# Attention and two MLPs on one core: the product on the swapped probabilities moved back in the first step of each chunk

## The edit

In the first step of a chunk (`n % TILES == 0`) the product of `m_hi` with the swapped probabilities, and the wait for the two transfers ahead of it, stand behind the first three products for the output. It is the last of the three products of tile `n` in half 0; it follows six other products of half 0. The other steps keep their order. Code between the two places is in the listing above.

```diff
@@ two_steps
                 h1_half(n, 0, m_lo, probs_t, False, False)
                 if followed:
                     h2_half(n2 - 1, 1, w_in2_hi, y_lo, False, False)
-                await_swapped(n)
-                h1_half(n, 0, m_hi, probs_s, False, True).then_inc(h1_ready, 1)
+                late = n % TILES == 0
+                if not late:
+                    await_swapped(n)
+                    h1_half(n, 0, m_hi, probs_s, False, True).then_inc(h1_ready, 1)
                 if followed:
                     h2_half(n2 - 1, 1, w_in2_lo, y_hi, False, True).then_inc(h2_ready, 1)
@@
                 if followed:
                     y_half(m - 1, 1, w_out1_hi, g1_lo, stop=True).then_inc(g1_used, 1)
+
+                if late:
+                    await_swapped(n)
+                    h1_half(n, 0, m_hi, probs_s, False, True).then_inc(h1_ready, 1)
 
                 if m2 >= 0:
                     pe.wait_ge(g2_split, m2 + 2)
```

## The computation

```python
a2k = softmax(scale * agents @ k.T)          # 49 agents, 12480 tokens, width 128
agent_v = a2k @ v
q2a = softmax(scale * q @ agents.T)
x = q2a @ agent_v                            # 12480 x 128
h = x @ w_in1                                # 128 -> 2048
g = where(h >= 1, h, where(h <= -1, 0, (h + 1)**2 / 4))
y = g @ w_out1                               # 2048 -> 128
h = y @ w_in2
g = s * maximum(h, 0)**2 + b
out = g @ w_out2
```

## Baseline

| What | Value |
|---|---|
| Profiled execution, its own time | 1084.27 us |
| Span | 1082.2 us |
| TensorE (PE) busy | 1054.1 us, 97% |
| ScalarE (ACT) busy | 935.3 us, 86% |
| VectorE (DVE) busy | 891.6 us, 82% |
| GpSimd (POOL) busy | 832.1 us, 77% |
| Chain that ended last | PE 47%, ACT 18%, DVE 16%, issue 9%, DMA 7% |
| DMA of `sb_probs_s` in that chain | 7% |

### Profiler output for the unedited kernel

The page is one execution under the profiler, slowest core; times in us unless marked ns, Lnnn a source line. Parts: engine busy times, 40 slices in busy tenths (PEclk is TensorE's granted clock), DMA queues, the critical chain, the costliest instruction groups (busy, mean ns, idle before and its releaser), DMA issues.

```text
span 1082.2 us, 25245 instructions
## 1 busy us (share of the span) xinstructions
PE 1054.1 (97%) x9355; PEld 947.6 (88%) x9355; DVE 891.6 (82%) x1461; ACT 935.3 (86%) x1748; POOL 832.1 (77%) x1222
## 2 busy tenths in 40 slices
PE   8898999999999999999999999999999999999998
PEld 7776989989889988889889989989989989889987
DVE  4788888888888888888888888888888888888876
ACT  3387898998998998998998898898898898898987
POOL 1765788788788888888888888888888888888850
PEclk9799999999999999999999999999999999999999
DMA  9800000000000000000000000000000000000000
GB/s 351 311 7 1 19 27 11 18 28 11 17 28 11 18 28 11 18 28 11 18 28 11 18 28 11 18 28 11 19 27 11 19 28 11 19 27 11 9 10 19
DMA packets 14873, 36.11 MB, mean 33 GB/s; under 512 B 1936, under 2 KB 10912, under 8 KB 14368
## 3 DMA queue, kind: packets, MB, share of 16 engines
q1 hardware_dynamic: 14752, 34.50, 9.0%
HBM read 23.40 MB, written 6.39 MB: 28 GB/s over the span
## 4 chain that ended last, share of the span: by engine, by line
PE 47%; ACT 18%; DVE 16%; issue 9%; DMA 7%; SPq 2%; POOL 0%; ACTq 0%; POOLq 0%; DVEq 0%
PE ps_h L664 11%; ACT sb_g_hi L1040 8%; DMA sb_probs_s<-sb_probs_t 7%; DVE ps_h L1300 6%; PE ps_h L659 6%; ACT sb_relu L1045 4%; PE ps_y L674 4%; PE ps_o L674 4%; PE ps_o L669 3%; PE ps_job L669 3%; DVE sb_g_lo L1285 3%; PE ps_job L674 3%; PE ps_y L669 3%; ACT sb_square L1032 2%; DVE sb_t_probs L1157 2%
## 5 line engine op out<-in xcount | busy, mean ns | idle before, releaser
L1430 POOL TENSOR_TENSOR sb_g_lo<-sb_square,sb_g_hi 128x500 fp32r<-128x500 f32 x376 | 478.8, 1273 | 31.4
L1300 DVE SCALAR_TENSOR_TENSOR ps_h<-sb_square,ps_h 128x500 f32<-128x500 f32 (+1 forms) x400 | 271.1, 678 | 49.7 <-ACT sb_square L1032 41.7
L1285 DVE SCALAR_TENSOR_TENSOR sb_g_lo<-ps_h,sb_g_hi 128x500 fp32r<-128x500 f32 (+1 forms) x400 | 269.8, 675 | 47.4 <-ACT sb_g_hi L1040 36.2
L1040 ACT ACTIVATE sb_g_hi<-ps_h 128x500 fp32r<-128x500 f32 (+1 forms) x400 | 233.5, 584 | 80.8 <-DVE ps_h L1300 79.3
L1290 DVE TENSOR_SCALAR sb_below<-ps_h 128x500 f32<-128x500 f32 (+1 forms) x376 | 253.3, 674 | 56.2 <-PE ps_h L659 53.0
L1052 ACT ACTIVATE sb_square<-sb_relu 128x500 f32<-128x500 f32 (+1 forms) x400 | 247.6, 619 | 6.7
L664 PE MATMUL ps_h<-sb_y_hi,sb_w_in_hi 64*128 64x500 f32 x748 | 245.0, 397 | 1.2 <-ACT sb_relu L1045 1.2
L664 PE MATMUL ps_h<-sb_y_hi,sb_w_in_lo 64*128 64x500 f32 x748 | 240.8, 388 | 0.0
L1032 ACT ACTIVATE sb_square<-sb_below 128x500 f32<-128x500 f32 (+1 forms) x376 | 234.4, 623 | 6.6
L664 PE MATMUL ps_h<-sb_y_lo,sb_w_in_hi 64*128 64x500 f32 x748 | 237.8, 384 | 0.0
L1045 ACT ACTIVATE sb_relu<-ps_h 128x500 f32<-128x500 f32 (+1 forms) x400 | 230.8, 577 | 4.1 <-PE ps_h L936 1.7
(11 more groups left out here) (195 smaller groups left out, 3244.7 us busy)
## 6 DMA issues: line engine op xcount, KB each, us to landing
sb_q_ring<-in_q SPq DMA_DIRECT2D x25, 250.0 KB, 3.2
sb_kv_ring<-in_v SPq DMA_DIRECT2D x12, 512.0 KB, 14.9
out<-sb_out_ring SPq DMA_DIRECT2D x24, 250.0 KB, 2.0
sb_kv_ring<-in_k SPq DMA_DIRECT2D x11, 512.0 KB, 10.0
sb_probs_s<-sb_probs_t SPq DMA_DIRECT2D x48, 95.7 KB
sb_w_stage<-in_moe_w_out SPq DMA_DIRECT2D x2, 1024.0 KB, 12.5
sb_w_stage<-in_moe_w_in SPq DMA_DIRECT2D x1, 1024.0 KB, 17.3
sb_w_in<-in_moe_w_in SPq DMA_DIRECT2D x1, 768.0 KB, 14.8
```

The source lines that it names most:

```text
L1040: nc.scalar.activation(g1_hi[:, place % SPLIT_RING, 0:width(n)], h1_bank(n, place), ACT.Relu).then_inc(g1_hi_ready, 1)
L1285: nc.vector.scalar_tensor_tensor(g1_lo[:, slot, 0:columns], h1_bank(n, place), 0.0, as_f32(g1_hi[:, slot, 0:columns]), ALU.max, ALU.subtra ...
L1300: nc.vector.scalar_tensor_tensor(h, square1[:, place % WORK_RING, 0:width(n)], 1.0, h, ALU.min, ALU.add).then_inc(g1_summed, 1)
L1430: nc.gpsimd.tensor_tensor(g2_lo[:, place % SPLIT_RING, 0:columns], square, as_f32(hi), ALU.subtract).then_inc(g2_split, 1)
```

## On the chip

New time over old: 1.011, so slower.

The changed kernel takes 1096.19 us (median of 5 runs) against 1083.4 us: a ratio of 1.011, 95% interval 1.0093 to 1.0127. One of the five runs was in a slow state, with a granted clock of 0.75 (1276.56 us), and is not in the ratio; the other four lie between 1094.15 and 1098.17 us, with a median of 1095.4. The forecast, 1089 us, had the direction and, for the greater part, the mechanism. The loss, 12.0 us, is twice the 5.6 that it said.

The account below looks back on a forecast made before the run. TensorE was to be held by ScalarE's relu, as late as the transfers: the 18 us gain is given back, and some 0.26 to 0.3 us times 21 adds about 6 us. Forecast 1089 us, range 1075 to 1098.

Parts of the forecast that it names:

- the wait for the transfers would vanish: TensorE, first step of a chunk: six products, some 1.35 us, put ahead cover the transfer wait of 21 times, 11.6 us.
- the 18 us that the lost slots would make: TensorE, chunk starts: the transfer wait removed completely would give 21 x 0.85 = 18 us, expected to be given back.
- the relu of the last step of the chunk before is as late as the transfer: Second MLP's first hidden-layer product: relu ends 558.32, bank wanted 558.05; start near 558.35 instead of 559.12, gain 0.7 to 0.8.
- VectorE would start 0.9 us later: VectorE's step on the moved product, at 559.32 before, begins at about 560.2, 0.9 later.
- the chain from there: Below, square, sum, ScalarE's rounding, next square, then the relu: moved by 0.9, it ends near 564.1 instead of 563.21.
- the last term of the sum: TensorE held for ScalarE's relu until about 564.15, 0.26 later, 0.3 with a weight load; times 21, about 6 us more.
- The opposite case of the forecast: ScalarE's relu is ahead of TensorE more often, half of 0.85 us stays, about 1074 us; chance of faster overall 0.23.
- the 0.85 us of lost slots: TensorE at a chunk's first step: next products at 558.79 and 0.33 later, instead of 0.22 after 557.82; about 0.85 us lost.

## Afterwards

### Why the prediction was right in direction and too small

The main cause: the late product makes VectorE and ScalarE later by 0.96 us at the start of every chunk, and TensorE then has to wait for ScalarE's relu of the second MLP before it may refill that bank. TensorE works through a chunk in eight pairs of steps, timed here from one product of `m_lo` with `probs_t`, the clocking product, to the next. The second pair grows from 4.77 to 5.48 us, more than the 0.37 us that the first pair wins. Delaying only VectorE's step by 1.3 us, with TensorE's order as it was, gave nearly the same loss (second pair 5.42 us, 1100.3 us). Moving the product by three places instead of six took the loss away (second pair 4.79 us, 1080.3 us).

- That the wait for the transfers would vanish was right: 11.6 us in 21 places before, none after. With the product at its old place, but reading unswapped data and without the wait ahead of it, the kernel took 1073.0 us, so about 10 us were to be had, not the 18 us that the lost slots would make.
- That the relu of the last step of the chunk before is as late as the transfer, and keeps part of the gain of the first pair, was right. TensorE was expected to start on that relu's bank some 0.5 us after the clocking product and did so at 0.57. With this relu taken first in the last step, and the product three places later, the first pair fell from 5.21 to 4.89 us.
- That VectorE would start 0.9 us later was right, 0.96 measured, and so was the chain from there. The refill of the bank was expected 0.26 later than before, counted from the clocking product, and came 0.21 later (6.28 after 6.07; 0.24 as the median of 21 chunks).
- The step that failed is the last term of the sum: TensorE is held "some 0.26 later than now, 0.3 with a weight load that is exposed again", times 21 chunks, about 6 us. It was mis-sized: measured, this term is 11.8 us. In those 21 chunks the first two pairs, as far as the sum had followed the chunk, lost 0.34 us each time, 7.1 together, not far from the forecast: the 0.24 and a load of 0.1 (0.33 us to the next product instead of 0.225). What stands behind them in the chunk had been put at nothing, and it lost another 2.7 us, 2.2 of them in the sixth pair (4.89 us after 4.77). And the new wait is in all 23 chunks that TensorE works through in two halves, not in 21: in the first and the last TensorE had waited little or nothing for the transfers, the first pair won nothing, and they lost 0.9 and 1.1 us.
- The 0.12 us of the sixth pair are for the most part a shift between the two halves of TensorE (rows 0 to 63 and the rows from 64). The clocking product is one of half 0. Timed by the product of half 1 beside it (`w_in2_hi` with `y_lo`), the sixth pair takes 4.75 us before and after, and the first two lose 0.37 instead of 0.34; the chunk loses 0.46 by either count. Half 0 enters the sixth pair 0.04 us ahead of half 1, where it was 0.04 behind before the change, and falls back in it. Why it does so, and where the last 0.09 us of the chunk come from, no run separated.
- Of the 12.0 us between the kernels (1095.4 and 1083.4) the term above accounts for 11.8, as far as one profiled execution of each can say it. These two executions differ by 2.1 us more, which stand at their start, ahead of the changed part.
- The opposite case of the forecast, that half of the 0.85 us of lost slots stays and the kernel takes 1074 us, did not come about with six places. It is what three places and the earlier relu gave: 1073.5 us, ratio 0.9902 (0.9876 to 0.9927).

My own first remedy failed for a reason that belongs to the mechanism. Taking the relu of the second step ahead of a square of the first MLP on ScalarE cut the second pair from 5.48 to 5.16 us, but the third and fifth grew by 0.23 and 0.18, and the kernel took 1098.2 us. TensorE is held by the lag of ScalarE and VectorE, which these reorderings moved about, not by one instruction.

### What to carry to other kernels

A wait that an engine has at one place may hide that the next resource is just as late. Before a product is moved past a wait, compare the ends of all that the following products need, not only the landing it waited for; here it was a relu that ended at 558.32, when without the transfers its bank would have been wanted at 558.05. Move a product just as far as its data is late (three places, 0.7 us) and no farther, since what hangs on it pays for each further place: the fourth took 0.23 us in the second pair and gave 0.13 in the first. When the shift is priced, follow it to the end of the period and count in how many periods it is paid, not only in how many the old wait stood. And count a wait of TensorE as its length and the weight load behind it, 0.1 us here.

### What the runs showed of the hardware

Products of the two row halves do not start strictly in the order of the program. In the kernel after, TensorE's program has at this place the moved product (half 0), then the first output product of the tile (line 674, half 0), then the next tile's product with `probs_t` (half 1). TensorE's timeline:

```profile
526.59 0.39 PE L659 MATMUL ps_h<-sb_probs_s,sb_m_hi 49*128 49x500 f32 x1
526.59 0.39 PE L659 MATMUL ps_h<-sb_probs_t,sb_m_hi 49*128 49x500 f32 x1
526.82 0.39 PE L674 MATMUL ps_y<-sb_g_hi,sb_w_out_hi 64*128 64x500 f32 x1
```

The third in the program starts with the first, and the second, which needs the busy half, 0.23 us after both. It is so in 22 of the 23 chunks with two halves. Two products of one half in a row, as the change makes them, so cost no slot of their own here. The Trainium skill says in "TensorE: Matmul & The Clock Gate", Part 2, that only weight loads are pulled ahead and that the products stay in program order. For two products in different row halves this trace shows otherwise, and the measurement decides.

The same section has the next weights load while the current product runs. This trace agrees: elsewhere the loads start some 0.22 us ahead of their products. Behind a wait they do not. The load for the product at 525.12, the first after the wait for the relu, starts at 525.12 as well; that product takes 0.49 us and the next follows after 0.33, against 0.38 and 0.225 elsewhere.
